# A gated recurrence with two mixtures of experts: paired ScalarE work in preparation, decays from the ends of each chunk, and expert blocks of two tiles in one matmul

## The edit

- From the second chunk on, ScalarE's square, logarithm, epsilon, cap, arctangent, sine, fold and cosine each take two batches in one instruction.
- ScalarE's first table is loaded ahead of its first wait.
- `sum_halves` and `spread_halves` are gone. Per chunk, the last row of `grow` and the first rows of `shrink` and of `loga` are copied by three DMAs into `ends`, turned by four transposes (`turn_ends`), spread over the partitions by two matmuls (`spread_ends`), and multiplied into the decay. The first chunk needs none.
- Experts: in a block of two tiles one matmul of the first layer takes both tiles (256 columns). The second layer stays at one tile a matmul. The ranks of a block's rows (made in the first mixture, for the second) are made together: 20 times in place of 31.
- The orders on all engines and of the loads are written anew, and the rows of a block are loaded two blocks ahead. The block of programs ends without a drain of GpSimd.

```diff
+        def load_first(c):
+
+            sp.wait_ge(shrink_ready, upto(c, B - 1))
+            sp.wait_ge(loga_ready, upto(c, B - 1))
+            if c > 1:
+                sp.wait_ge(ends_turned, c - 1)
+            sp.dma_start(ends[B:2 * B], shrink[0:1]).then_inc(first_loaded, 16)
+            sp.dma_start(ends[2 * B:3 * B], loga[0:1]).then_inc(first_loaded, 16)
+
+        def load_last(c):
+
+            sp.wait_ge(grow_ready, upto(c, B - 1))
+            if c:
+                sp.wait_ge(ends_turned, c)
+            sp.dma_start(ends[0:B], grow[P - 1:P]).then_inc(last_loaded, 16)
...
         def square(c, b):
-            act.wait_ge(a_loaded[b], 16 * (c + 1))
+            here = batches(c, b)
+            for i in range(here.start, here.stop):
+                act.wait_ge(a_loaded[i], 16 * (c + 1))
             if c:
-                act.wait_ge(loga_ready, upto(c - 1, b))
-            nc.scalar.activation(sq[:, b], a_in[:, b], ACT.Square).then_inc(squared, 1)
+                act.wait_ge(loga_ready, upto(c - 1, here.stop - 1))
+            nc.scalar.activation(sq[:, here], a_in[:, here], ACT.Square).then_inc(squared, 1)
...
         def growth(c, b):
             act.wait_ge(log_cum, upto(c, b))
             if c:
                 act.wait_ge(qw_ready, upto(c - 1, b))
+                act.wait_ge(last_loaded, 16 * c)
             nc.scalar.activation(grow[:, b], cum[b % 2][:, 0:GW], ACT.Exp, scale=-1.0, bias=cap_up[:]).then_inc(grow_ready, 1)
 
         def shrinkage(c, b):
             act.wait_ge(log_cum, upto(c, b))
             if c:
                 act.wait_ge(kw_ready, upto(c - 1, b))
+            if c > 1:
+                act.wait_ge(first_loaded, 32 * (c - 1))
             nc.scalar.activation(shrink[:, b], cum[b % 2][:, 0:GW], ACT.Exp, bias=cap_down[:]).then_inc(shrink_ready, 1)
 
         def factors(c):
-            act.wait_ge(faclog_ready, c + 1)
-            if c > 1:
-                act.wait_ge(in_ready, B * (c - 1))
-            nc.scalar.activation(fac[:], fac_log[:], ACT.Exp, scale=-1.0, bias=cap_chunk[0:D2]).then_inc(fac_ready, 1)
+
+            act.wait_ge(decays_taken, c)
+            nc.scalar.activation(decays[:, :, 2], decays[:, :, 2], ACT.Exp, scale=-0.5, bias=cap_half[0:D2]).then_inc(first_ready, 1)
...
+        nc.scalar.preload_act_table_set("trig_and_small")
         act.wait_ge(consts_ready, CONSTS - 6)
         square(0, 0)
-        nc.scalar.preload_act_table_set("trig_and_small")
         angle(0, 0)
...
-        def read_halves(c):
-            dve.wait_ge(half_cum, c + 1)
-            if c:
-                dve.wait_ge(dec_cum, c)
-            nc.vector.tensor_copy(half_sums[:], cum[0][0:D2, 0:2 * PAIRED]).then_inc(half_read, 1)
+        def read_ends(c):
+            dve.wait_ge(ends_turned, c)
+            if c > 1:
+                dve.wait_ge(spread_out, c - 1)
+            nc.vector.tensor_copy(ends_t[:], cum[0][0:D2, 0:(H // 2) * 3 * B]).then_inc(ends_read, 1)
+
+        def take_decays(c):
+            dve.wait_ge(spread_out, c)
+            if c > 1:
+                dve.wait_ge(fac_ready, c - 1)
+            nc.vector.tensor_copy(decays[:].rearrange("p h r b -> p (h r b)"), cum[1][0:D2, 0:H * 3 * B]).then_inc(decays_taken, 1)
 
         def factor(c):
-            dve.wait_ge(dec_cum, c + 1)
-            sums = cum[1][0:D2, 0:4 * PAIRED].rearrange("p (h g t) -> p h g t", g=PAIRED, t=2)
-            last, out = (log_out[:, (c - t) % 2].rearrange("p (g h) -> p h g", h=2) for t in (1, 0))
-            if c:
-                dve.wait_ge(fac_taken, c)
-                dve.wait_ge(faclog_ready, c)
-                if c > 1:
-                    dve.wait_ge(fac_ready, c - 1)
-                nc.vector.tensor_tensor(fac_log[:].rearrange("p (g h) -> p h g", h=2), last, sums[:, :, :, 1],
-                                        ALU.add).then_inc(faclog_ready, 1)
-            else:
-                dve.sem_inc(faclog_ready, 1)
-            nc.vector.tensor_copy(out, sums[:, :, :, 0]).then_inc(fac_taken, 1)
+
+            dve.wait_ge(decays_taken, c)
+            nc.vector.tensor_tensor(decays[:, :, 0], decays[:, :, 0], decays[:, :, 1], ALU.mult).then_inc(both_ready, 1)
+            dve.wait_ge(both_ready, c)
+            dve.wait_ge(first_ready, c)
+            if c > 1:
+                dve.wait_ge(in_ready, upto(c - 2, B - 1))
+            nc.vector.tensor_tensor(fac[:], decays[:, :, 0], decays[:, :, 2], ALU.mult).then_inc(fac_ready, 1)
...
-        def sum_halves(c):
-
-            pe.wait_ge(loga_ready, upto(c, B - 1))
-            if c:
-                pe.wait_ge(frac_ready, upto(c, 2))
-            else:
-                pe.wait_ge(shrink_ready, upto(0, 2))
-                pe.wait_ge(grow_ready, upto(0, 2))
-            for g in range(PAIRED):
-                last = nc.tensor.matmul(cum[0][0:D2, 2 * g:2 * g + STREAM],
-                                        loga[:, 2 * g:2 * g + 2].rearrange("p h d -> p (h d)"), halves[:], start=True, stop=True)
-            last.then_inc(half_cum, 1)
-
-        def spread_halves(c):
-
-            pe.wait_ge(half_read, c + 1)
-            if c:
-                pe.wait_ge(frac_ready, upto(c, 3))
-            else:
-                pe.wait_ge(shrink_ready, upto(0, 3))
-                pe.wait_ge(grow_ready, upto(0, 3))
+        def turn_ends(c):
+
+            pe.wait_ge(first_loaded, 32 * c)
+            pe.wait_ge(last_loaded, 16 * c)
+            pe.wait_ge(shrink_ready, upto(c, 2))
+            pe.wait_ge(grow_ready, upto(c, 2))
+            for j in range(H // 2):
+                last = nc.tensor.transpose(cum[0][0:D2, j * 3 * B:(j + 1) * 3 * B], ends[:, j * D2:(j + 1) * D2],
+                                           ident[0:3 * B, 0:3 * B])
+            last.then_inc(ends_turned, 1)
+
+        def spread_ends(c):
+
+            n = (H // 2) * 3 * B
+            pe.wait_ge(ends_read, c)
+            pe.wait_ge(shrink_ready, upto(c, 3))
+            pe.wait_ge(grow_ready, upto(c, 3))
             for h in range(2):
-                last = nc.tensor.matmul(cum[1][0:D2, 2 * PAIRED * h:2 * PAIRED * (h + 1)],
-                                        spread[:, h].rearrange("p r d -> p (r d)"), half_sums[:], start=True, stop=True)
-            last.then_inc(dec_cum, 1)
+                last = nc.tensor.matmul(cum[1][0:D2, n * h:n * (h + 1)], spread[:, h].rearrange("p r d -> p (r d)"), ends_t[:],
+                                        start=True, stop=True)
+            last.then_inc(spread_out, 1)
...
         def xT_out(g):
+            k, t = place_of(g)
             act.wait_ge(xT_full, g + 1)
-            nc.scalar.copy(xT[:, g % 2], xp[g % 2][:, 0:DM].rearrange("p (c t) -> p c t", t=P)).then_inc(xT_ready, 1)
-
-        def relu(g, half):
-            act.wait_ge(h_full, 2 * g + half + 1)
-            nc.scalar.activation(hT[:, HB * half:HB * (half + 1), :], hp[half][:, :].rearrange("p (f t) -> p f t", t=P),
+            nc.scalar.copy(xT[:, k % 2, :, t * P:(t + 1) * P], xp[g % 2][:, 0:DM].rearrange("p (c t) -> p c t", t=P)
+                           ).then_inc(xT_ready, 1)
+
+        def relu(k, i):
+            n = len(tiles(k))
+            w = 4 // n
+            act.wait_ge(h_full, fills(k) + i + 1)
+            nc.scalar.activation(hT[:, w * i:w * (i + 1), 0:n * P], hp[i % 2][:, :].rearrange("p (f t) -> p f t", t=n * P),
                                  ACT.Relu).then_inc(h_ready, 1)
...
-        def rank(g):
-
-            pe.wait_ge(onehot_ready, g + 1)
-            if g == 0:
+        def rank(k):
+
+            n = len(tiles(k))
+            last = tiles(k)[-1]
+            pe.wait_ge(onehot_ready, last + 1)
+            if k == 0:
                 pe.wait_ge(tables[0].counted, 2)
             else:
-                pe.wait_ge(slots_ready, g)
-            if g == KNOWN:
+                pe.wait_ge(slots_ready, tiles(k)[0])
+            if k == KNOWN_BLOCK:
                 pe.wait_ge(tables[1].counted, 1)
-            if g == KNOWN - 1 or g == TILES - 1:
-                pe.wait_ge(before_ready, g + 2)
-                nc.tensor.matmul(routed_ps, consts.ones[:], before[:, (g + 1) % HOT, :], start=True, stop=True)
-            nc.tensor.matmul(rank_ps, consts.strict[:], onehot[:, g % HOT, :], start=True, stop=False)
-            nc.tensor.matmul(rank_ps, consts.ones[:], before[:, g % HOT, :], start=False, stop=True).then_inc(ranked, 1)
-
-        def tile_of(g):
-            k, _ = block_of(g)
+            if k == KNOWN_BLOCK - 1 or k == BLOCKS - 1:
+                pe.wait_ge(before_ready, last + 2)
+                nc.tensor.matmul(routed_ps, consts.ones[:], before[:, (k + 1) % HOT, 0, :], start=True, stop=True)
+            hot = onehot[:, k % HOT, 0:n, :].rearrange("p t e -> p (t e)")
+            base = before[:, k % HOT, 0:n, :].rearrange("p t e -> p (t e)")
+            nc.tensor.matmul(rank_ps[:, 0:n * E], consts.strict[:], hot, start=True, stop=False)
```

(231 more changed lines are left out.)

1572 lines of the change are left out of this document (705 added, 867 removed).

## The program it belongs to

```python
mag = np.sqrt(a_re * a_re + a_im * a_im)
scale = np.minimum(mag, 0.999) / (mag + 1e-06)
a_re_n, a_im_n = (a_re * scale, a_im * scale)
for t in range(S):                       # S_re, S_im: [B, H, D, D]
    S_re, S_im = (ar * S_re - ai * S_im + kv, ar * S_im + ai * S_re)
    y[:, :, t] = np.einsum('bhd,bhde->bhe', q[:, :, t], S_re)
# first mixture: logits = x @ w_gate + bias of the row's modality
e_idx = np.argmax(logits, axis=1)
for e in range(E):
    h = np.maximum(x[mask] @ w1[e], 0.0)
    out[mask] = gate_w[mask, None] * (h @ w2[e])
# second mixture: the same without bias, only where x @ w_skip > 0, and x is added
```

## Where the time went without the edit

| what | value |
|---|---|
| time, median of 3 runs | 1029.23 us (1028.88 to 1031.58) |
| profiled execution: its own time, span | 1027.97 us, 1026.1 us |
| TensorE (PE) busy | 980.6 us, 96% |
| weight load (PEld) busy | 823.9 us, 80% |
| VectorE (DVE) busy | 495.5 us, 48% |
| ScalarE (ACT) busy | 359.1 us, 35% |
| GpSimd (POOL) busy | 170.3 us, 17% |
| DMA | 182.88 MB, mean 178 GB/s |
| PE idle before the angle sums (L1740), mostly until ScalarE's `theta` | 19.1 us |
| mean granted clock of TensorE | 0.991 of full speed |

### Its profile

The page is one execution under the profiler, slowest core; times in us unless marked ns, Lnnn a source line. Parts: engine busy times, 40 slices in busy tenths (PEclk is TensorE's granted clock), DMA queues, the critical chain, the costliest instruction groups (busy, mean ns, idle before and its releaser), DMA issues. The chain is left out here.

```text
span 1026.1 us, 18302 instructions
## 1 busy us (share of the span) xinstructions
PE 980.6 (96%) x6758; PEld 823.9 (80%) x6758; DVE 495.5 (48%) x1597; ACT 359.1 (35%) x705; POOL 170.3 (17%) x216
## 2 busy tenths in 40 slices
PE   2799999999999999999999999999999999999995
PEld 0687898999998778878887887788788787887884
DVE  7888999888643756655655565652000000000000
ACT  6889979885432222212221222111111111111110
POOL 6233234322301101000100100011010010010100
PEclk9899999999999999999999999999999999999998
DMA  6422233313226947556755675566567555776540
GB/s 201 135 77 84 81 108 93 102 47 94 63 78 243 305 154 248 192 193 247 255 177 192 232 264 177 194 222 227 207 233 270 212 195 201 259 263 214 203 180 8
DMA packets 40280, 182.88 MB, mean 178 GB/s; under 512 B 6634, under 2 KB 20245, under 8 KB 29824
## 3 DMA queue, kind: packets, MB, share of 16 engines
q1 hardware_dynamic: 34688, 167.49, 47.8%
q0 software_dynamic: 5504, 14.22, 3.7%
HBM read 163.49 MB, written 20.92 MB: 180 GB/s over the span
## 5 line engine op out<-in xcount | busy, mean ns | idle before, releaser
L2557 PEld LDWEIGHTS cum<-e_xT,e_w_sb 128*128 128x128 f32 x2976 | 339.6, 192 | 9.3 <-issue 1.3
L2557 PE MATMUL cum<-e_xT,e_w_sb 128*128 128x128 f32 x2976 | 344.9, 276 | 1.1 <-ACT e_xT L2411 1.1
L2574 PE MATMUL sc<-e_w_sb,e_hT 128*128 128x384 f32 x992 | 330.2, 486 | 0.0
L2574 PEld LDWEIGHTS sc<-e_w_sb,e_hT 128*128 128x128 f32 x992 | 183.6, 190 | 115.0
L2415 ACT ACTIVATE e_hT<-cum 128x512 f32<-128x512 f32 x124 | 74.0, 597 | 427.3 <-PE cum L2557 427.3
L2510 DVE SCALAR_TENSOR_TENSOR e_xs_sb<-sc,e_xs_sb 128x384 f32<-128x384 f32 x31 | 19.2, 618 | 296.4 <-PE sc L2574 296.4
L2453 DVE CUSTOM_DVE_ANT_0 e_product<-e_xs_sb,e_gwb 128x384 f32<-128x384 f32 x279 | 135.8, 553 | 0.0
L2517 POOL DMA_INDIRECT rows_dram<-e_xs_sb,e_slot x31 | 33.2, 1071 | 318.3 <-DVE e_slot L2487 318.3
L2523 POOL DMA_INDIRECT out_x<-e_xs_sb,e_token x31 | 30.5, 983 | 295.0 <-DVE e_token L2508 275.0
L1819 PE MATMUL yp<-state_in,qkT 96*128 96x96 f32 x384 | 74.4, 275 | 1.8 <-DVE prob L1314 1.7
L1821 PE MATMUL yp<-v_in,prob 128*128 128x96 f32 x384 | 74.2, 275 | 0.0
(11 more groups left out here) (272 smaller groups left out, 1031.1 us busy)
## 6 DMA issues: line engine op xcount, KB each, us to landing
e_w_sb<-in_moe_w SPq DMA_DIRECT2D x80, 1536.0 KB, 7.4
e_xs_sb<-rows_dram SPq DMA_DIRECT2D x62, 193.0 KB, 5.8
a_in<-in_a SPq DMA_DIRECT2D x24, 384.0 KB, 3.4
qk_in<-in_qk SPq DMA_DIRECT2D x24, 384.0 KB, 3.4
v_in<-in_v SPq DMA_DIRECT2D x24, 192.0 KB, 2.4
rows_dram<-filler SPq DMA_DIRECT2D x20, 193.0 KB, 3.2
e_gwb<-in_moe_gates SPq DMA_DIRECT2D x1, 1728.0 KB, 6.9
rows_dram<-e_xs_sb,e_slot POOLq DMA_INDIRECT x31, 6.0
```

The costliest lines, as they stand in the source:

```text
L2557: last = nc.tensor.matmul(hp[f // HB][:, (f % HB) * P:(f % HB + 1) * P], w1_sb[:, k % 2, c, f * P:(f + 1) * P], xT[:, g % 2, c, :], start= ...
L2574: last = nc.tensor.matmul(yp[g % 2], hT[:, f, :], w2_sb[:, k % 2, f, :], start=(f == 0), stop=(f == KF - 1))
```

## A guess before measuring

TensorE was taken to bound the kernel almost everywhere; 13 us (sums of halves), 8 (first layer), 7 (ranks) and 3 (start) sum to 31 us, with VectorE perhaps holding back 2: 1000 us, 8 times in 10 between 984 and 1015 us.

## Measured

Run time went down by 2.7%.

The changed kernel takes 1000.97 us (median of 4 runs, 999.77 to 1006.22), the kernel before 1029.06 us (median of 4, 1028.07 to 1031.58) beside it: a ratio of 0.9733, 95% interval 0.9695 to 0.9772. Measured once more later, beside fresh runs of the kernel before (1028.45 us), it took 1004.82 us, ratio 0.9782 (0.9762 to 0.9802). The profiled execution has a span of 999.0 us against 1026.1 us, 27.1 us less.

A forecast was written before the change was run, and what follows sets the result against it.

The forecast's parts named there:

- TensorE bounds it: Almost the whole kernel: TensorE is busy all the time in the experts and from 200 to 250 us of the attention.
- The sums of halves: Attention, TensorE: 17.3 us of work go, four transposes and two matmuls per chunk cost 4 us, 13 us net.
- VectorE keeps 2 us of that: Middle of the attention: VectorE, which keeps all its large work, may hold the gain to some 2 us less.
- ScalarE's pairing is worth little: Attention: little of what ScalarE saves by pairing batches counts, since ScalarE has slack in both stretches; no size given.
- 256 columns in place of twice 128: Experts' first layer: 0.224 us a record against 0.232 us for two; 1,056 records save about 8 us.
- The ranks: Ranks on TensorE: 9.0 and 11.4 us busy, of which 11 of 31 go, saving 7 us.
- The start: Start of the kernel: earlier table and new order gain 3 us of the 19 us for which TensorE waited.
- The way to a slower kernel: Attention: decays wait for exponentials and transfers, five chunks lose 9 us each, 45 against 31 gained, 1043 us; slower 0.06.

## Review

### Why the prediction was right, and which of its terms were not

The forecast was 1000 us, 984 to 1015 us, by TensorE's work that goes; 1000.97 us was measured, and 1004.82 us in a second set. The main cause of the measured gain is less work on TensorE, which is busy 96% of the span before and after: 15 us of it in the attention and 12 us in the experts. About 7 us more come from a drain of GpSimd that no longer stands at the end, which the forecast had left out. Against it stand a passage from the attention to the experts that got 5 us longer, also left out, and a term that was 3 us too large. That the sum still hit the time so closely is luck.

- **TensorE bounds it: held.** With 16 matmuls a chunk put back on TensorE alone, without their old dependences, 14.1 us of work, the attention ended 10.4 us later (an estimated 12 us at an equal clock), and the kernel took 1013.98 us, against 1000.97 and 1004.82 us without them.
- **The sums of halves, 17.3 us gone and 4 us for what replaces them, 13 us: held.** From start to start the old sums and their spreading took 18.2 us and the new transposes and spreading take 3.1 us. The attention ends 12.9 us earlier in the first profiled execution (last gate logits at 312.48 us against 325.34 us) and 15.7 us earlier in a second one (309.62 us), for 15.1 us of work.
- **VectorE keeps 2 us of that: not shown.** The 12.9 us are 2.2 us less than the work, but by another cause. TensorE's idle time up to the last gate logits hardly changed: 33.4 us before, 32.6 us and 33.4 us in the two executions of the changed kernel. The first of them lost about 1.5 us to a fall of the granted clock to 0.50 near 64 us, which the second didn't have.
- **ScalarE's pairing is worth little: held.** With the paired instructions made singly, the kernel took 1005.18 us against 1004.82 us, and its first expert started 1.1 us later than in an execution with the same fall of the clock. The Trainium skill, page "VectorE: DVE Perf Modes", section "The TRN2 errata — SBUF-src ops pay a fixed extra latency per instruction", gives a ScalarE instruction from SBUF to SBUF 224 cycles at 1.2 GHz besides its elements, which is 187 ns. The durations agree, as two squares of 839 ns became one of 1479 ns, 199 ns less. The time saved is smaller: with 80 instructions more ScalarE was busy 8.7 us longer (361.4 us against 352.7 us), 0.11 us each, because single instructions in a row overlap in the trace. A saving on an engine with slack stays on that engine.
- **256 columns in place of twice 128, 8 us: held.** The line through records of 128 and 384 columns gave 0.224 us against 0.232 us; from start to start the first layer of two tiles takes 10.36 us against 10.72 us, 22 times 0.36 us, 7.9 us. With one tile a matmul put back, the experts took 8.2 us more.
- **The ranks, 7 us: too large.** The step that failed took busy times of two groups whose records overlap, 9.0 and 11.4 us for 31 times, 0.66 us each time. From the first start of a rank to the start of what follows it is 0.36 us, so 11 times less is 4 us. The Trainium skill, page "Perfetto Trace Analysis", section "Tensor Engine Instruction (MATMUL, LD_WEIGHTS)": the end of a matmul in a profile is computed, not observed. The trace agrees: the rank's second line lasts 0.37 us by its record, and the next matmul starts 0.22 us after it began.
- **The start, 3 us from the earlier table and the new order: came in part, and not from the table.** ScalarE's first angle is ready at 8.49 us (7.97 and 0.52 us) in the changed kernel and at 8.30 us before. Before, ScalarE's table of functions was loaded by 7.77 us and VectorE's first ratio, which the angle is made of, was ready at 7.49 us, so loading it earlier could give 0.3 us at most; in the changed kernel the ratio is ready at 7.93 us and the angle waits for it. TensorE's first angle sum starts at 8.63 us, against 8.45 us. The waits of the changed kernel put its 8.6 us down to GpSimd's constants, but these cost only the last 0.1 us (who waited for whom, total, times, longest, and ScalarE's angle with its own wait):

```profile
PE cum L1726 <- POOL spread L572: 8.6, 1, 8.6
...
7.97 0.52 ACT L764 ACTIVATE theta<-theta 128x384 f32<-128x384 f32 x1 [2.80 <-DVE theta L1210]
```

The next angle sums start 3.4 us earlier (16.67 us against 20.04 us), and a longer wait for VectorE's `frac` takes part of that back (6.1 us against 2.0 us). TensorE has started its first 100 records by 45.1 us, against 47.2 us before (43.8 us in the second profiled execution): an estimated gain of 1 to 3 us, as the two orders have somewhat different matmuls by then. No run tests the earlier table or this order alone.

- **The drain, not in the forecast.** It was named in the change and given no price. The kernel before had 9.6 us from the start of the last store to the end, though the store landed after 2.0 us: 7 us that belong to no instruction on the page. With the drain put back the changed kernel's 2.5 us became 9.6 us again.
- **The passage to the experts, not in the forecast.** 4.6 us of what the attention gained are given back: TensorE waits 3.8 us for the first rows, and two tiles in place of one must be turned and copied before the first matmul. The rows' load waits for stores that share the DMA engines with 1.5 MB of weights: the last one landed 7.9 us after its issue. With the rows asked for first it landed after 2.9 us and the rows were issued 5 us earlier, but then the weights came last, and the experts started only 1.3 us sooner. The weights can't be asked for sooner in this kernel, as the table that tells which expert comes first is written at 304.4 us.
- **The way to a slower kernel, transfers and exponentials ahead of the decays, 9 us a chunk: did not come.** TensorE's longest wait for a decayed state is 1.2 us.

By stages, the forecast had 14 us for the attention with its start (12.9 us measured in the first profiled execution), 15 us for the experts (11.7 us), nothing for the passage (4.6 us lost) and nothing for the end (7.1 us gained): 29 us against 27.1 us. In the experts 7.9 us of the wide matmul and 4 us of the ranks make 11.9 us; the first block's first layer lost 1.4 us to the lower clock (11.82 us from start to start, against 10.44 us at most in the others), so about 1 us more was gained that is not assigned.

### What to carry to other kernels

On an engine that is always busy, price work by the distance from one start to the next in the timeline; when two lines alternate, each group's busy time holds the stretch in which their records overlap, and their sum counts it twice. The same holds for the durations of short instructions that follow each other on ScalarE. Look also at what lies between the last instruction and the end of the span, as a fixed 7 us there is a term like any other. And when a stage is to end earlier, ask whether the loads of the next one can start earlier as well; here the first weights wait for a table of the routing, and a third of the attention's gain was given back.

### What the runs showed of the hardware

- The granted clock of TensorE fell from its upper level (2.4 GHz, 1.00) to the lower (1.2 GHz, 0.50) after TensorE had been busy 0.88 us of the 2 us from 98 to 100 us and 0.84 us of the next 2 us; it stayed there to about 112 us. From the wait just before it (97.99 us) to the next wait behind it (130.43 us) that execution, of the kernel with one tile a matmul, took 32.4 us, and the changed kernel 27.5 us (99.06 to 126.54 us): the fall cost 5.0 us. In the kernel with the drain put back TensorE was idle for the same 1.02 and 1.27 us there and was busy 0.98 and 0.73 us of the two stretches, and the clock did not fall. The nine executions of the changed kernel lie in two groups, 1000 to 1001 us and 1003 to 1006 us; the mean granted clock (0.993 or more against 0.991 or less) tells them apart, and experiments are better compared by stages at an equal clock than by medians.
- The same fall came behind the wait for the first rows in the changed kernel, and the first layer of the first block took 11.98 us, not 10.5 us. The stretches of 2 us, with the busy time and instructions of TensorE, its weight loads, VectorE, ScalarE and GpSimd, the granted clock, the DMA engines' share and GB/s:

```profile
314.00:316.00 2.00, 0.00 (x0) 0.00 (x0) 1.46 (x10) 0.23 (x1) 0.00 (x0) 0.84 0.20 46
316.00:318.00 2.00, 0.81 (x4) 0.78 (x5) 0.00 (x0) 0.00 (x0) 0.00 (x0) 0.50 0.88 248
```
